# Loads and order of work in the opening of an attention and two-layer kernel: halves of the first v tiles on two queues, third turn ahead of the second product, loads of the next block held until the third

## The diff under test

The lower half of each of the first three v tiles stays on SyncE's queue; the upper half goes to GpSimd's queue, with a semaphore of its own for each tile, and `values` of block 0 waits for both. The third `turn_probs` moves ahead of the second `values`, with a `fill` of four columns of blocks ahead of it in place of two `fill` of two. SyncE waits for the third product with v, not the second, before it issues q and k of block 1, and weight tile 2 goes ahead of them.

```diff
+        def v_half(n, half):
+            return (vals_at(n)[head_rows(half), :].rearrange("p (r x) -> p r x", r=2),
+                    v_in[n, :, :].rearrange("(r p) (o x) -> o p r x", r=2, o=2)[half, :, :, :])
...
+        v_upper = sems("v_upper", NSUB)
...
         def v_sem(n):
             if n < 3 * NSUB:
-                return (v_landed[n % 3], 32 * (n // 3 + 1))
+                return (v_landed[n % 3], 32 * (n // 3) + 16)
...
-                for half in range(2):
-                    sp.dma_start(vals_at(n)[head_rows(half), :].rearrange("p (r x) -> p r x", r=2),
-                                 v_in[n, :, :].rearrange("(r p) (o x) -> o p r x", r=2, o=2)[half, :, :, :])\
-                      .then_inc(v_sem(n)[0], 16)
+                for half in range(2 if n >= NSUB else 1):
+                    sp.dma_start(*v_half(n, half)).then_inc(v_sem(n)[0], 16)
...
             load_wi(0)
             load_v(2)
             load_wi(1)
-            sp.wait_ge(pv_done, 2)
+            sp.wait_ge(pv_done, 3)
+            load_wi(2)
             load_qk(NSUB)
             load_qk(NSUB + 1)
-            for f in range(2, 6):
+            for f in range(3, 6):
                 load_wi(f)
...
+            for n in range(NSUB):                       # GpSimd
+                pool.wait_ge(qk_done, min(n + 2, NSUB))
+                pool.dma_start(*v_half(n, 1)).then_inc(v_upper[n], 16)
...
                 pe.wait_ge(*v_sem(n))                   # TensorE, values(n)
-                if t:
+                if t == 0:
+                    pe.wait_ge(v_upper[n], 16)
+                else:
                     pe.wait_ge(shifted, NSUB * (t + 1))
...
             values(0)
             fill(7, 2)
             turn_probs(1)
-            fill(6, 2)
+            fill(6, 4)
+            turn_probs(2)
             values(1)
-            turn_probs(2)
-            fill(7, 2)
             values(2)
             fill(7, 2)
```

## What the kernel has to compute

```python
# chunked attention: 4 batches, 8 heads, 768 tokens, head size 64, chunks of 32
for c in range(nc):
    q_c = q[:, :, c_start:c_end]
    k_full = np.concatenate([mem_k, k[:, :, l_start:r_end]], axis=2)     # 8 + up to 56 keys
    v_full = np.concatenate([mem_v, v[:, :, l_start:r_end]], axis=2)
    scores = scale * np.matmul(q_c, k_full.transpose(0, 1, 3, 2))
    scores = scores - np.max(scores, axis=-1, keepdims=True)
    a = np.exp(scores)
    a = a / (np.sum(a, axis=-1, keepdims=True) + 1e-09)
    out[:, :, c_start:c_end] = np.matmul(a, v_full)
x = out.transpose(0, 2, 1, 3).reshape(3072, 512)
h = x @ w_in                       # 512 -> 2048
x = (h * np.cos(h)) @ w_out        # 2048 -> 512
h = np.maximum(np.maximum(x @ w1, x @ w2), x @ w3)                       # 512 -> 768
return h @ w_out2                  # 768 -> 512
```

## Baseline

| | |
|---|---|
| time, median of 3 runs (lowest to highest) | 946.23 us (946.0 to 948.93) |
| profiled execution: its time, its span | 946.61 us, 944.8 us |
| granted clock of TensorE, mean, as a share of 2.4 GHz | 0.998 |
| busy: TensorE, VectorE, ScalarE, GpSimd | 934.0 (99%), 682.5 (72%), 510.0 (54%), 185.3 (20%) us |
| chain that ended last: TensorE, VectorE, DMA, ScalarE, issue | 89%, 6%, 2%, 1%, 1% |

### Profiler output for the unedited kernel

One profiled execution on the slowest core, in us unless ns is written; L12 is line 12 of the kernel. 1 busy time (PEld: TensorE's weight loads), 2 busy tenths in 40 slices (PEclk: granted clock), 3 DMA queues, 4 the chain that ended last, 5 costly groups with the idle time before them and its releaser, 6 DMA issues.

```text
span 944.8 us, 21207 instructions
## 1 busy us (share of the span) xinstructions
PE 934.0 (99%) x9008; PEld 915.8 (97%) x9008; DVE 682.5 (72%) x945; ACT 510.0 (54%) x681; POOL 185.3 (20%) x207
## 2 busy tenths in 40 slices
PE   7999999999999999999999999999999999999998
PEld 4999999999999999999999999999999999999998
DVE  4767676686766789899989899757446347678771
ACT  3788797877978984343343345443224224344541
POOL 0021112122121211001000003931000002657720
PEclk9999999999999999999999999999999999999999
DMA  7992556455553443444454343331120201335522
GB/s 247 295 322 109 173 173 223 146 190 183 193 188 123 163 159 121 134 134 157 143 191 136 123 132 102 114 123 57 63 105 34 101 34 56 123 101 202 182 108 78
DMA packets 59166, 135.59 MB, mean 144 GB/s; under 512 B 5568, under 2 KB 15296, under 8 KB 59072
## 3 DMA queue, kind: packets, MB, share of 16 engines
q1 hardware_dynamic: 48704, 98.58, 32.2%
q0 software_dynamic: 10368, 35.66, 10.4%
HBM read 87.03 MB, written 47.19 MB: 142 GB/s over the span
## 4 chain that ended last, share of the span: by engine, by line
PE 89%; DVE 6%; DMA 2%; ACT 1%; issue 1%; SPq 0%; DVEq 0%; ACTq 0%
PE ps L640 28%; PE ps L642 27%; PE ps L641 27%; PE ps L682 3%; DVE units L1245 3%; PE ps L654 2%; PE ps L665 1%; ACT units L947 1%; DVE units L1270 1%; DVE work L1231 1%; DMA work<-v_in 1%; DMA work<-g_dram 0%; DMA work<-qk_in 0%; DVE units L1225 0%; DVE work L1229 0%
## 5 line engine op out<-in xcount | busy, mean ns | idle before, releaser
L640 PE MATMUL ps<-units 128*128 128x384 f32 (+1 forms) x1936 | 603.5, 312 | 1.5 <-DVE units L1245 1.2
L642 PE MATMUL ps<-units 128*128 128x384 f32 (+1 forms) x1936 | 599.8, 310 | 0.0
L641 PE MATMUL ps<-units 128*128 128x384 f32 (+1 forms) x1936 | 599.7, 310 | 0.0
L640 PEld LDWEIGHTS ps<-units 128*128 128x128 f32 x1936 | 367.3, 190 | 4.0 <-DVE units L1245 1.6
L641 PEld LDWEIGHTS ps<-units 128*128 128x128 f32 x1936 | 367.4, 190 | 0.0
L642 PEld LDWEIGHTS ps<-units 128*128 128x128 f32 x1936 | 367.3, 190 | 0.0
L947 ACT CAST units<-work 128x1024 fp32r<-128x1024 f32 x96 | 85.8, 939 | 121.0 <-DVE work L1231 113.8
L1097 ACT COPY work<-ps 128x384 f32<-128x384 f32 (+1 forms) x144 | 63.5, 454 | 146.2 <-PE ps L642 144.9
L1245 DVE TENSOR_TENSOR units<-work,units 128x1024 fp32r<-128x1024 f32 x96 | 101.5, 1099 | 8.7 <-ACT units L947 8.7
L537 POOL DMA_DIRECT2D g_dram<-work x64 | 46.7, 729 | 293.5 <-DVE work L1208 293.5
L1203 DVE SCALAR_TENSOR_TENSOR work<-work 128x768 f32<-128x768 f32 x64 | 61.1, 954 | 41.5 <-ACT work L922 41.5
(11 more groups left out here) (92 smaller groups left out, 772.8 us busy)
## 6 DMA issues: line engine op xcount, KB each, us to landing
g_dram<-work POOLq DMA_DIRECT2D x64, 384.0 KB, 3.8
work<-g_dram SPq DMA_DIRECT2D x48, 512.0 KB, 3.8
work<-qk_in SPq DMA_DIRECT2D x18, 768.0 KB, 6.5
work<-w_in POOLq DMA_DIRECT2D x40, 256.0 KB, 3.5
h_dram<-work SPq DMA_DIRECT2D x24, 384.0 KB, 2.9
work<-h_dram SPq DMA_DIRECT2D x18, 512.0 KB, 4.1
work<-y_dram SPq DMA_DIRECT2D x8, 768.0 KB, 6.2
out<-work SPq DMA_DIRECT2D x22, 256.0 KB, 2.3
```

The lines of the kernel that those rows point to most:

```text
L640: pe.matmul(o, wh, mh, start=start, stop=False, skip_group_check=onto)
L641: pe.matmul(o, wh, ml, start=False, stop=False, skip_group_check=onto)
L642: return pe.matmul(o, wl, mh, start=False, stop=stop, skip_group_check=onto)
```

## A guess before measuring

TensorE was taken as the chain in the first 30 us, idle twice; the third product with v ending about 3.3 us sooner, less about 0.9 us waiting for keys, gave a 2.4 us shift: 943.8 us, range 942.4 to 946.8.

## Timing with the edit

The kernel needs nearly the same time, 0.46% more.

The changed kernel took 952.05 us (median of 6 runs, 950.82 to 952.95) against 947.58 us for the kernel before in the same comparison (6 runs, 945.99 to 949.62). The ratio is 1.0046, 95% interval 1.0029 to 1.0062: slower by 4.5 us, where 943.8 us, 2.4 us faster, was forecast.

A forecast was written before the change was run, and what follows sets the result against it.

The forecast's parts named there:

- the 1.93 us for which TensorE stood at issue near 18.5 us: TensorE's idle from 18.57 us, just after block 1's q and k loads begin; likelier than not caused by those loads.
- the forecast 19.1: End of the third product with v, near 19.1 instead of 22.44 us, if the held loads caused the issue wait.
- 0.9 us of waiting for keys before hidden tile 2: Block 1's second key tile lands near 26.5 us, its scores wanted near 25.6; about 0.9 us lost.
- the 7.3 us of the forecast: Block 1's loads start at 19.2 us; the second key tile, behind weight tile 2, lands near 26.5.
- The third turn: Put ahead on TensorE: about 0.6 us for the turn, then 1.1 and 1.4 us for the last two products.
- about 1 was forecast: Two queues land the first v near 12.6 instead of 13.56 us, about 1 us sooner, carrying through only in part.
- The prediction's strongest way to a slower kernel: Issue wait stays, third product ends near 21.1, held keys take 8.6 us, scores end some 2 us later; slower: 0.10.

## Afterwards

### Why the prediction was wrong

**The main cause of the loss is the longer hold.** Holding q and k of block 1 until the third product with v moved the start of their loads from 18.03 to 22.17 us. The transfer of instructions that TensorE needs in its fifth product with v then came at 52.80 us instead of 48.11, and TensorE stood still for 3.70 us in the middle of that product. With the hold alone added to the kernel before, the time was 953.31 us (ratio 1.0051, 1.0033 to 1.0069); with the whole change but the hold let go at 18.3 us, it was 946.26 us (ratio 0.9988, 0.9964 to 1.0011) and the stall was gone. In five kernels the transfer came 30.1 to 30.8 us after the start of those loads (before 18.03 and 48.11, changed 22.17 and 52.80, early release 18.26 and 49.08, hold alone 23.09 and 53.26, weight tiles 0 and 1 loaded first 25.77 and 55.91), so it moves with them, and the three with a late start all stall, for 3.05 to 3.70 us, where the two with an early one do not. (A sixth, in which two weight tiles were moved into that stream ahead of the keys, began the keys at 22.45, had the transfer at 54.41, 32.0 us later, and stalled for 3.13 us.)

**Why it is the transfer.** Over the kernel before, the changed one and the four that were run besides, TensorE has ten such waits, six near 18 to 22 us and four near 51 to 55, and each ends 1.3 to 1.5 us after a transfer has ended. All six of the first kind come after 705 recorded instructions of TensorE (matmuls, weight loads and a few semaphore waits), all four of the second after 1,729, whatever the order of work: 1,024 apart, with four transfers from the one to the other, 256 instructions for each. TensorE's own pace doesn't explain the late transfer: with the early release it began when 1,491 instructions had begun, and the changed kernel had passed that count at 48.94 us, 3.9 us before its transfer. In all six kernels this later transfer begins only when the last of the 2 KB pieces of that stretch has begun, 0.05 to 2.7 us after it (last piece 47.84 and transfer 48.11 before, 52.75 and 52.80 changed). The trace doesn't show when a transfer is asked for, only when it moves; that it waits behind the loads is inferred from these shifts.

**The sum of the loss.** From the fourth and fifth products (49.45 against 49.22 us) to the sixth (64.63 against 59.01) the changed kernel loses 5.4 us: 3.70 us of standstill, about 2.65 us of slower work behind it (the rest of the fifth product 0.67, the next turn 1.04 instead of 0.59, the hidden tiles up to the sixth product 7.77 instead of 6.24), less a wait of 0.96 us ahead of the sixth product that the kernel before had and the changed one has not. The slower work is the clock: the granted clock fell during the standstill, was 0.50 (1.2 GHz) from 55 to 57 us and 0.64 on average from 55.2 to 62, where the kernel before has 1.00.

**The steps that failed.** Two did, one for the gain and one for the loss. The gain: the prediction took the 1.93 us for which TensorE stood at issue near 18.5 us to come from the loads of block 1, which begin at 18.03, and called that likelier than not. They had merely begun at the same moment. With those loads held, and no packet of any load beginning between 18.5 and 21.5 us, the wait was 2.51 us; with the hold as the only change it was 2.22. The DMA view of the changed kernel for 18.5 to 21.5 us:

```profile
DMA packets 0, 0.00 MB, mean 0 GB/s; under 512 B 0, under 2 KB 0, under 8 KB 0
```

What it waits for is a transfer of instructions that came at 17.81 us (18.04 before), when the packets of the v tiles and weight tiles 0 and 1 were nearly through; with the two weight tiles taken out of those loads the transfer came at 16.54 and the wait fell to 0.60 us, in part because the product that it cuts through began 0.74 us later. Cause and bystander stood side by side in the trace. Since the wait stayed, the third product with v ended at 21.78 us instead of the forecast 19.1 (22.44 before).

The loss: the prediction priced the hold at 0.9 us of waiting for keys before hidden tile 2, and put what the hold does to everything loaded behind those keys at nothing, without a reason. That term was the outcome: the stream ran some 4 us later, and the standstill with the slow work behind it cost 5.4 us between 49 and 65 us. The term that it did price was near nothing: the second key tile landed 7.5 us after the release (21.80 to 29.29), about the 7.3 us of the forecast, for which its sum shows no row, and the scores waited 0.12 us for it.

**What held, and what is not shown.** The third turn fits ahead of the second product as thought. The first v landed at 12.94 us against 13.56, a gain of 0.62 where about 1 was forecast, but the second queue is not shown to be its cause: with the hold as the only change, on one queue and with the opening of the kernel before, it landed at 12.97. The third product with v ended 0.66 us sooner than before (21.78 against 22.44), but with the hold let go early, after the same opening, it ended at 22.60, because there the granted clock was 0.50 during that product. In the changed kernel the lead was gone by hidden tile 1 (26.25 against 26.29 us): the 12 matmuls of hidden tile 0 took 3.72 us against 3.07, with the granted clock at 0.50 until 25.9 us, where the kernel before was back at 1.00 by 25.1. With the hold let go early, queues and order together are worth nothing that can be measured.

**The way to the other side.** The prediction's strongest way to a slower kernel was that the wait at issue stays and the held keys land late, 948.2 us. The wait stayed, but the keys cost little, since scores began at 28.51 us, 28.54 before. So the kernel came out slower by another way than the one named, from 50 us on, a place that the sum did not look at; that this rival pointed to the right side was in part luck.

The Trainium skill, page "Runtime: NRT & Kernel Launch", section "Instruction fetch mechanics", says that instructions are refilled in blocks of 16 KB (256 instructions) and that the cost of crossing a block is "mostly hidden". The trace agrees on the blocks (71 of 16 KB, 254 matmuls and weight loads each on average) and not on the cost in the opening: 2.51 and 3.70 us here, with DMA engines busy ahead of them.

### What to carry to other kernels

Where an engine stands at "issue", above all in the middle of a run of equal instructions, look for the transfers of the instruction queue and for the loads ahead of them, before a load that starts at the same time is blamed. To hold back a stream of loads moves its end as well: follow it to where it ends and see what else, instructions among it, has to come through just then. In stretches with many short instructions (128 matmuls for two products with v within 2 us) a full DMA queue can cost more than the load that is waited for: here 5.4 us against 0.12.

### What the runs showed of the hardware that was not expected

A transfer of 16 KB of instructions, which itself took 0.9 to 1.5 us in the first 60 us of the changed kernel, comes late while the DMA engines work through some 2 MB of loads, most of it in 2 KB pieces: TensorE ran dry for 2.51 us at 18 and for 3.70 us at 51 us. It went on 1.3 to 1.4 us after the transfer had ended (transfers ended at 18.94 and 53.88 us, work went on at 20.37 and 55.18). Stores by GpSimd's queue came late in the same stretch: the first was issued at 44.16 us in the changed kernel and the queue's first packet after it began at 50.65, 6.5 us later; before, it was issued at 43.11 and the first packet began at 47.88, 4.8 us later. No run tests what holds them up. A standstill costs twice: after 3.70 us without work TensorE's granted clock stood at 0.50, and the work behind it took 2.65 us more.
